# Moving GpSimd's low parts, the first split of x and the w_in2 pieces between steps of the stage schedule

## What was changed

GpSimd's difference `rl_b = rf - t_b` is issued in step `yt` and not in `r`. The last high and low part of h of a unit are made in step `rv` of the stage, ahead of the first `x2` portion, instead of in that portion (the last unit keeps the old place). The first three wo1 chunks are loaded one h group later and split in step `rv`. The first split of x moves from the first step of stage 2 to step 14 of stage 1. The twelve w_in2 pieces are cut in steps 0, 1, 1, 2 to 10 of stage 2, where two pieces shared steps 1, 3 and 5 before.

```diff
-        CUT_AT += [(2, i) for i in (0, 1, 1, 2, 3, 3, 4, 5, 5, 6, 7, 8)]
+        CUT_AT += [(2, i) for i in (0, 1, 1, 2, 3, 4, 5, 6, 7, 8, 9, 10)]
...
+        def unit_of(g):
+            return (g - 1) // 2 - 1 if g % 2 and g >= 3 else None
...   schedule
-                    if (g, i) == (2, 0):
-                        run("xs", 0, 0)
...
+                    if (g, i) == (1, 14):
+                        run("xs", 0, 0)
...   sync
-                if (kind, g, x) == ("h", 0, (4, 0)):
+                if (kind, g, x) == ("h", 0, (5, 0)):
                     sp.wait_ge(lo_cut, len(PIECES))
                     for n in range(WS):
                         load_chunk(n)
...   gpsimd
-                if kind == "r":
+                if kind == "yt":
                     pool.wait_ge(rf_ok, g + 1)
                     pool.tensor_tensor(rl_b[:, :, :], rf[:, :, :], t_b[:, :, :], ALU.subtract).then_inc(rl_ok, 1)
...
-                if (kind, g, x) == ("h", 0, (5, 2)):
+                if (kind, g) == ("rv", 3):
                     for n in range(WS):
                         low_chunk(n)
                 if kind == "h" and x[1] == 0 and x[0] > 0:
                     low_h(g, x[0] - 1)
-                if kind == "x2" and x[0] == 0:
+                if kind == "rv" and unit_of(g) is not None:
+                    low_h(unit_of(g), M1 - 1)
+                if (kind, g, x[0] if kind == "x2" else 0) == ("x2", UNITS - 1, 0):
                     low_h(g, M1 - 1)
...   scalar
+                if kind == "rv" and unit_of(g) is not None:
+                    high_h(unit_of(g), M1 - 1)
+                if (kind, g) == ("rv", 3):
+                    for n in range(WS):
+                        high_chunk(n)
...
-                    if (u, m) == (0, 5):
-                        for n in range(WS):
-                            high_chunk(n)
...
-                    if m == 0:
+                    if (u, m) == (UNITS - 1, 0):
                         high_h(u, M1 - 1)
```

## What the kernel has to compute

```python
for t in range(S):
    y[:, :, t] = np.einsum('bhd,bhde->bhe', rt, state)
    Sa = np.einsum('bhde,bhe->bhd', state, at)
    state_decay = state * wt[:, :, None, :] - np.einsum('bhd,bhe->bhde', Sa, bt)
    state = state_decay + np.einsum('bhd,bhe->bhde', vt, kt)
...
h = np.maximum(np.maximum(x @ w1, x @ w2), x @ w3)    # 320 -> 768
x = h @ w_out                                         # 768 -> 320
...
h = x @ w_in                                          # 320 -> 2048
g = h * np.tanh(np.where(h > 20.0, h, np.log1p(np.exp(np.minimum(h, 20.0)))))
out = g @ w_out                                       # 2048 -> 320
```

## Where the time went without the edit

| | before |
|---|---|
| time, median of 3 runs | 1195.17 us (1194.83 to 1197.04) |
| profiled execution | 1199.68 us, span 1198.0 us, mean granted clock 0.98 |
| TensorE matmul busy | 1140.5 us (95%) |
| VectorE, ScalarE, GpSimd busy | 555.7, 611.7, 624.4 us |
| GpSimd remainder part (L447), 24 times | 36.6 us busy; 94.1 us idle before it, for VectorE's xf (L870) |

### One profiled run, no edit

One profiled execution on the slowest core, in us unless ns is written; L12 is line 12 of the kernel. 1 busy time (PEld: TensorE's weight loads), 2 busy tenths in 40 slices (PEclk: granted clock), 3 DMA queues, 4 the chain that ended last, 5 costly groups with the idle time before them and its releaser, 6 DMA issues.

```text
span 1198.0 us, 50439 instructions
## 1 busy us (share of the span) xinstructions
PE 1140.5 (95%) x22388; PEld 1071.2 (89%) x22388; DVE 555.7 (46%) x962; ACT 611.7 (51%) x1492; POOL 624.4 (52%) x703
## 2 busy tenths in 40 slices
PE   6777899999999999999999999999999999999998
PEld 6667899999999999998999899999999999999897
DVE  5664534634544544553553463464454454453120
ACT  2544565356456355455545436535645545545534
POOL 6543756357257246446356435625725734634746
PEclk7788999999999999999999999999999999999999
DMA  5434434133242333333332314413323233311212
GB/s 149 131 94 121 115 105 115 42 103 104 57 112 80 85 96 86 93 89 81 100 91 76 97 51 110 116 44 103 93 67 108 80 89 94 84 53 50 82 52 67
DMA packets 111065, 106.79 MB, mean 89 GB/s; under 512 B 51713, under 2 KB 93953, under 8 KB 110849
## 3 DMA queue, kind: packets, MB, share of 16 engines
q1 hardware_dynamic: 110848, 103.56, 31.2%
HBM read 95.65 MB, written 3.93 MB: 83 GB/s over the span
## 4 chain that ended last, share of the span: by engine, by line
PE 85%; DVE 6%; POOL 4%; issue 2%; ACT 2%; DMA 1%; SPq 0%; DVEq 0%; ACTq 0%; POOLq 0%
PE bank L617 34%; PE bank L485 19%; PE bank L665 14%; PE bank L502 3%; PE bank L644 3%; PE bank L509 3%; PE bank L525 2%; PE bank L591 2%; PE bank L563 2%; DVE t_b L866 2%; POOL x_b L447 1%; PE bank L515 1%; POOL hl L468 1%; DVE rvu L888 1%; DMA room<-wi 1%
## 5 line engine op out<-in xcount | busy, mean ns | idle before, releaser
L472 POOL TENSOR_TENSOR wl<-room,wh 128x320 fp32r<-128x320 f32 x264 | 232.2, 883 | 35.3 <-ACT wh L695 32.3
L462 POOL TENSOR_TENSOR gl<-room,gh 128x256 fp32r<-128x256 f32 x192 | 147.6, 771 | 132.4 <-ACT room L792 131.6
L866 DVE TENSOR_TENSOR t_b<-bank,level 128x512 bf16<-128x512 f32 x120 | 82.6, 688 | 240.3 <-PE bank L485 240.2
L695 ACT ACTIVATE wh<-room 128x320 fp32r<-128x320 f32 x264 | 123.9, 470 | 117.5 <-PE bank L665 47.4
L468 POOL TENSOR_TENSOR hl<-room,hh 128x256 fp32r<-128x256 f32 x72 | 66.0, 917 | 213.6 <-ACT hh L695 213.6
L695 ACT ACTIVATE x_b<-bank 128x512 bf16<-128x512 f32 x120 | 71.7, 598 | 147.8 <-PE bank L485 147.1
L792 ACT ACTIVATE gh<-bank 128x256 fp32r<-128x256 f32 x192 | 73.8, 384 | 101.0 <-PE bank L617 100.3
L617 PE MATMUL bank<-x_hi,w_hi 128*128 128x256 f32 x648 | 119.2, 292 | 5.3 <-issue 3.9
L665 PE MATMUL bank<-wh,gh 128*128 128x320 f32 x384 | 121.9, 317 | 0.0
L931 DVE TENSOR_TENSOR room<-bank,room 128x256 f32<-128x256 f32 x144 | 60.9, 423 | 125.7 <-PE bank L617 112.7
L665 PE MATMUL bank<-wl,gh 128*128 128x320 f32 x384 | 118.3, 308 | 0.0
(11 more groups left out here) (124 smaller groups left out, 2670.7 us busy)
## 6 DMA issues: line engine op xcount, KB each, us to landing
room<-wo SPq DMA_DIRECT2D x264, 160.0 KB, 2.3
st<-bk SPq DMA_DIRECT2D x24, 512.0 KB, 4.8
dec<-wdec SPq DMA_DIRECT2D x24, 260.0 KB, 3.6
ak<-a_in SPq DMA_DIRECT2D x48, 128.0 KB, 4.3
r<-rv_in SPq DMA_DIRECT2D x24, 256.0 KB, 2.7
v<-rv_in SPq DMA_DIRECT2D x24, 256.0 KB, 3.1
tv<-vt_in SPq DMA_DIRECT2D x48, 80.0 KB, 2.7
vu<-vt_in SPq DMA_DIRECT2D x48, 80.0 KB, 2.6
```

Of the source, the lines that this page charges most:

```text
L462: pool.tensor_tensor(gl[:, n % M2 % GT, :], gr[:, n % GR, :], gh[:, n % M2 % GT, :], ALU.subtract).then_inc(gl_ok, 1)
L472: pool.tensor_tensor(wl[:, n % WS, :], wr[:, n % WR, :], wh[:, n % WS, :], ALU.subtract).then_inc(wl_ok, 1)
L695: return nc.scalar.activation(o, i, ACT.Copy, scale=scale)
L866: nc.vector.tensor_tensor(t_b[:, :, :], pt(P_T), wide(level_mask[x]), ALU.mult).then_inc(e_t, 1)
```

## Measured

New time over old: 0.9844, so faster.

The kernel takes 1177.46 us after the change (median of four runs, 1176.40 to 1179.59) against 1196.11 us before in the same comparison (1194.83 to 1198.32). The ratio is 0.9844, 95% interval 0.9822 to 0.9867: 18.7 us less, between 15.9 and 21.3. The direction was right. The time lies inside the range, but only 0.5 us above its lower end, and the sum, 12.0 us, lies outside the measured interval: it was too small.

What follows compares the result with a forecast made beforehand. The prediction took TensorE, busy 1140.5 of 1198.0 us, to bound the kernel, with only its queue's waits to win. It summed 7.7 + 3.2 + 2.0 - 0.9 = 12.0 us and forecast 1183.2 us, range 1177 to 1190.

Steps and rivals of the forecast that it cites:

- The wait for the chunk's low part: First stages of pairs: TensorE's ten waits for a wo1 chunk's low part go, 7.7 us; chunk ready over 2 us early.
- The loss in the second stages: Second stages of pairs: remainder part, now behind the down chunks' low parts, can delay the last gl; 0.9 us lost in all.
- The large form of this term: If the last gl lies on the path in all twelve second stages, 1.54 us each costs 18.5 us; about 1200.8 us.
- The first split of x: Once, first expert portion: 3.92 us wait for x's split; splitting earlier delays VectorE's next masks about a microsecond; gain 3.2 us.
- The pieces and the first chunks: Once: spreading paired pieces, which hold ScalarE 2.25 us and TensorE 1.42 us, with earlier unit 0 chunk work, gains 2.0 us.

## Looking back

### Why the direction was right and the sum too small

**The main cause.** TensorE bounds the kernel, and two groups of its waits went, each shown by a kernel that had only that part. Moving GpSimd's remainder part and last low part of h alone made the kernel 11.0 us faster (8.5 to 13.7); moving alone what happens once (the first split of x, the w_in2 pieces, the first wo1 chunks) made it 9.3 us faster (6.8 to 11.9). The whole change gave 18.7 us (15.9 to 21.3). In the traces, the waits that the prediction priced and the slow matmuls right behind them account for some 13 us of this; the rest was in no term of the prediction and is told under what stays open. That the time still fell inside the stated range, 1177 to 1190 us, is owed to the range's width: two terms came out larger than priced, one was not seen in the end, and some 5 us came from elsewhere.

**The wait for the chunk's low part: right mechanism, a little undersized.** The prediction said that GpSimd's queue held the low part of a wo1 chunk behind the remainder part and the last low part of h, that TensorE waited 0.77 us for it ten times, and that all 7.7 us would be won. Nine of the waits, in the first stages of the pairs from stage 4 to stage 20, went; the tenth, in stage 2, gave place to a longer one for another reason. The chunk's low part is now ready 1.4 us early, less than the "over 2 us" forecast, but enough. The ordinary first stage of a pair became shorter by a bit more than its wait, 44.27 us to about 43.35: without the wait the 27 matmuls of the portion start before the matmuls ahead of them have ended, and the chain of waits has 3.17 us for them where it had 3.41. Against the trace with only the once-only work moved, the ten first stages are 8.4 us shorter.

The two GpSimd moves are not two gains. With the remainder part alone the kernel took 10.5 us less (7.8 to 13.2), as much as with both; with the low part of h alone 7.4 us less (4.9 to 9.9). The chunk's low part came 0.77 us too late, and each move takes more than that out of the queue ahead of it (1.54 and 1.14 us). The intervals overlap, so the runs do not say which of the two is the better one to move.

**The loss in the second stages: wrong.** The prediction took off 0.9 us because the remainder part might delay gl, the low part that the last `down` portion of a stage needs. Nine second stages together became 0.3 us longer, 0.03 us each, and no wait of TensorE for gl shows before or after. The large form of this term, 18.5 us if every such stage paid the whole 1.54 us, was also counted for twelve stages, where the trace before has ten that hold both the remainder part and `down` work.

**The first split of x: the step that was mis-sized.** The prediction priced it at the wait, 3.92 us less a loss on VectorE's next masks, 3.2 us. With that move alone the kernel took 6.3 us less (3.5 to 9.3), and stages 2 and 3 were 5.4 us shorter. The masks did start 1.2 us later (97.81 against 96.57), but no wait of TensorE for that one shows. The larger missing part is TensorE's clock. After standing idle for 3.92 us the engine ran the next portion at a granted clock of 0.60, and its 24 matmuls took 4.59 us; with the split early there is no idle stretch, the clock is 1.00, and they take 3.06 us (2.96 with that move alone). In the kernel with only the w_in2 pieces moved, where the split stayed late, they took 4.60 us again behind a 3.84 us wait. So 3.7 us of wait and 1.5 us of slow matmuls go together, 5.2 us where the prediction had 3.2, and the trace before showed both.

**The pieces and the first chunks: right in their place, lost again in the trace of the whole change.** Predicted 2.0 us. Alone the kernel took 4.0 us less, with a wide interval (1.1 to 6.9), and its stages 2 and 3 were 2.35 us shorter. The waits went as forecast: with the early split alone TensorE still stood 1.14 and 0.80 us behind ScalarE's pieces in stage 2, and with the pieces and chunks moved as well these two waits are gone and stages 2 and 3 take 98.16 us instead of 99.78. After the whole change they take 99.88 us. The difference is at the end of stage 2, at the wait for the fourth wo1 chunk, which also bears what the later start of the chunks costs. In both traces its transfer is issued 36.5 us into stage 2, counted from the stage's product z; it lands 3.4 us later with only the once-only work moved, where TensorE waits 1.37 us and keeps its clock, and 3.9 us later after the whole change, where it waits 1.95 us and the clock falls. Why it lands later was not tested. The timeline after shows ScalarE idle for 5.06 us until that transfer lands, and TensorE for 1.95 us behind it:

```profile
137.04 1.31 ACT L701 ACTIVATE wh<-room 128x320 fp32r<-128x320 f32 x3 [5.06 <-DMA room<-wo]
...
138.60 0.36 PE L650 MATMUL bank<-hh,wh 128*128 128x256 f32 x1 [1.95 <-POOL wl L478]
...
139.39 0.38 PE L650 MATMUL bank<-hh,wh 128*64 128x256 f32 x1
139.56 0.41 PE L650 MATMUL bank<-hh,wl 128*64 128x256 f32 x1
139.78 0.41 PE L650 MATMUL bank<-hl,wh 128*64 128x256 f32 x1
139.99 0.41 PE L650 MATMUL bank<-hh,wh 128*128 128x256 f32 x1
```

Here too the wait is followed by a slow stretch: 27 matmuls take 4.94 us, where behind a wait at the higher clock they took 3.41. The starts are 0.21 us apart where they were 0.12 us apart before the wait. The Trainium skill, page "TensorE: Matmul & The Clock Gate", section "Wait — 56ns, not 53.3ns?", gives start to start as the columns over 1.2 GHz when cold, and over 2.4 GHz plus 2.5 ns when warm; for 256 columns that is an estimate of 213 and 109 ns. The cold figure agrees with the 0.21 us here; the warm one is under the 0.12 us of this trace, and the trace decides.

**What GpSimd's moves cost in stage 2.** Stages 2 and 3 became longer with GpSimd's two moves alone (105.17 to 107.01 us) and with the remainder part alone (106.52), and they are 1.7 us longer after the whole change than with the once-only work alone. In each of these three traces a portion of stage 2 ran at the lower clock behind a wait; the prediction had no such term.

**What stays open.** Some 5 us of the gain have no term in the prediction. The two profiled executions differ by 20.6 us: 5.3 us in stages 2 and 3, about 8.4 us in the ten first stages as said above, 4.9 us more in the same stages, 2.4 us behind them (1.8 us of it in the last store), less the 0.3 us of the second stages. The 4.9 us lie in the main in stages 8, 14 and 16 of the execution before, where TensorE stood 0.93, 1.77 and 0.41 us for nothing that the profile shows and ran at the lower clock behind the longest stop. Such stops follow a pattern over the eight traces, one of each kernel (stops of TensorE with no shown reason between 200 and 1090 us):

| kernel | GpSimd's moves | stops, us |
|---|---|---|
| before | none | 0.93, 1.77, 0.41 |
| all that happens once | none | 0.93 |
| first split of x alone | none | 0.79, 0.94 |
| w_in2 pieces and first chunks alone | none | 0.67 |
| GpSimd's two moves | both | none |
| remainder part alone | one | none |
| last low part of h alone | one | 0.22 |
| after | both | none |

So the stops went, but for 0.22 us, wherever GpSimd's order changed, and in three of the four other kernels one stands in stage 21 at the same group of matmuls. This fits the runs: GpSimd's two moves alone gave 11.0 us (8.5 to 13.7), where their waits less the loss in stage 2 make 6.6. But each trace is one execution, how a reordering on GpSimd would end these stops was not shown, and chance is not ruled out. The profiled execution before was itself 3.6 us over the median of its runs, the one after 2.1 us.

### What to carry to other kernels

Price a wait of TensorE with the rows behind it, not by its own length: if the granted clock is low in the portion that follows, the difference in that portion's time is part of the gain (here 1.5 us on top of 3.7). When several instructions on an in-order queue stand ahead of one that is late, ask how late it is: any one of them that is longer may be enough, and the moves then do not add. What a start-up stage wins in one place can be lost at its next late transfer, so look at what ends the stage. When the runs give more than the terms add up to, look for waits that no term named.

### What was not expected of the hardware

The clock fell behind idle stretches much shorter than the 3.92 us one. After 1.95 us, at the end of stage 2 after the whole change, the matmuls kept their 0.12 us spacing for 0.8 us, then ran 0.21 us apart for 3.4 us. After 1.77 us, in stage 14 before, the next 24 matmuls took 4.56 us instead of 3.02, at a granted clock of 0.55 over the first 3.8 us. The length of the wait alone does not tell: the same wait of 1.43 us for VectorE's mask in stage 2 was followed by a granted clock of 1.00 before the change, and of 0.50, 0.55 and 0.53 in the kernels with both GpSimd moves, with the remainder part alone and with the low part of h alone. (The wait ahead of it, for ScalarE, was 0.72 us before and 0.71 us in the last of these.) With both GpSimd moves the next 24 matmuls took 5.27 us. A stop of 1.37 us, in the kernel with only the once-only work moved, was followed by 1.00.
